# Low halves of the forms of x, copies of the first y and the orders of the first stage, in attention followed by two mixtures

**Trace summary.** How to read it: one execution, slowest core, us unless ns; L and a number is a source line. 1 busy time by engine, 2 the same in 40 slices (tenths; PEclk the granted TensorE clock), 3 DMA queues, 4 the chain that set the end, 5 groups by cost and what they waited for, 6 DMA issues and landing times.

```text
span 1157.3 us, 16598 instructions
## 1 busy us (share of the span) xinstructions
PE 1128.2 (97%) x6160; PEld 1028.6 (89%) x6160; DVE 712.4 (62%) x1102; ACT 306.6 (26%) x617; POOL 410.4 (35%) x516
## 2 busy tenths in 40 slices
PE   9996999999999879999999999999999999999998
PEld 7874899999999869999999999999999999999997
DVE  6868976666668875555555555555555555555555
ACT  5675321212123331112222111222221112222111
POOL 1576533433371554132242231322422314224210
PEclk9998899999999989999999999999999999999999
DMA  9630000000010001010010000100101001001012
GB/s 367 248 117 17 1 19 19 19 19 19 1 37 1 32 23 32 6 36 19 18 36 13 24 19 17 36 18 18 36 2 35 18 18 36 18 18 37 1 55 109
DMA packets 12603, 46.75 MB, mean 40 GB/s; under 512 B 1552, under 2 KB 1552, under 8 KB 11536
## 3 DMA queue, kind: packets, MB, share of 16 engines
q1 hardware_dynamic: 12560, 46.18, 11.3%
HBM read 41.46 MB, written 4.72 MB: 40 GB/s over the span
## 4 chain that ended last, share of the span: by engine, by line
PE 94%; DVE 3%; issue 1%; ACT 1%; DMA 0%; POOL 0%; DVEq 0%; POOLq 0%; ACTq 0%
PE bank L1103 31%; PE bank L1105 30%; PE bank L1104 30%; PE bank L1173 1%; PE bank L1132 1%; PE bank L1147 1%; PE bank L1331 1%; PE bank L1160 1%; DVE xf L818 1%; DMA u_raw<-in_exp_w 0%; DVE xf_raw L805 0%; DVE xf_raw L803 0%; DVE xf_raw L800 0%; DVE acc L942 0%; DVE rden L776 0%
## 5 line engine op out<-in xcount | busy, mean ns | idle before, releaser
L1103 PE MATMUL bank<-xf,uf 128*128 128x384 f32 x966 | 328.0, 340 | 15.4 <-ACT snap L518 5.9
L1105 PE MATMUL bank<-xf,uf 128*128 128x384 f32 x966 | 326.4, 338 | 0.0
L1104 PE MATMUL bank<-xf,uf 128*128 128x384 f32 x966 | 326.3, 338 | 0.0
L944 DVE SCALAR_TENSOR_TENSOR acc<-bank,pg,acc 128x512 f32<-128x512 f32 x270 | 202.7, 751 | 169.5 <-PE bank L1105 169.4
L555 ACT ACTIVATE hT<-bank 128x384 fp32r<-128x384 f32 x192 | 94.2, 491 | 516.3 <-DVE bank L916 446.3
L1103 PE MATMUL bank<-u,hT 128*128 128x512 f32 x576 | 224.5, 390 | 1.6 <-POOL u L371 1.4
L1105 PE MATMUL bank<-u,hT 128*128 128x512 f32 x576 | 225.0, 391 | 0.0
L1104 PE MATMUL bank<-u,hT 128*128 128x512 f32 x576 | 224.9, 390 | 0.0
L1103 PEld LDWEIGHTS bank<-xf,uf 128*128 128x128 f32 x966 | 183.8, 190 | 22.2 <-issue 15.8
L1104 PEld LDWEIGHTS bank<-xf,uf 128*128 128x128 f32 x966 | 184.0, 190 | 1.8
L1105 PEld LDWEIGHTS bank<-xf,uf 128*128 128x128 f32 x966 | 183.9, 190 | 0.0
(11 more groups left out here) (104 smaller groups left out, 1251.3 us busy)
## 6 DMA issues: line engine op xcount, KB each, us to landing
stage<-in_exp_w SPq DMA_DIRECT2D x16, 512.0 KB, 3.3
u_raw<-in_exp_w SPq DMA_DIRECT2D x16, 512.0 KB, 3.3
kT<-in_k SPq DMA_DIRECT2D x4, 1152.0 KB, 10.2
qb<-in_q SPq DMA_DIRECT2D x6, 768.0 KB, 7.3
out<-acc SPq DMA_DIRECT2D x18, 256.0 KB, 2.0
vb<-in_v SPq DMA_DIRECT2D x4, 1024.0 KB, 8.5
stage<-in_moe_w SPq DMA_DIRECT2D x8, 512.0 KB, 3.3
stage<-in_moe_w3t SPq DMA_DIRECT2D x4, 512.0 KB, 6.2
```

Of the source, the lines that this page charges most:

```text
L944: nc.vector.scalar_tensor_tensor(acc[:, tile, :], O_BANK[t % TT], scale, acc[:, tile, :], ALU.mult, ALU.add).then_inc(acc_added, 1)
L1103: nc.tensor.matmul(ps, w_hi_, x_hi_, start=start, stop=False, skip_group_check=onto)
L1104: nc.tensor.matmul(ps, w_hi_, x_lo_, start=False, stop=False, skip_group_check=onto)
L1105: return nc.tensor.matmul(ps, w_lo_, x_hi_, start=False, stop=stop, skip_group_check=onto)
```

**Starting point.**

| | before |
|---|---|
| median of 3 runs | 1158.01 us (1154.11 to 1158.81) |
| profiled execution, its own time | 1159.52 us |
| its span | 1157.3 us |
| mean granted clock of TensorE | 0.988 |
| TensorE busy | 1128.2 us (97%) |
| VectorE busy | 712.4 us (62%) |
| ScalarE busy | 306.6 us (26%) |
| GpSimd busy | 410.4 us (35%) |
| chain that ended last | PE 94%, DVE 3%, issue 1%, ACT 1% |

**Computes.**

```python
q_s = softmax(q, axis=-1)                 # max taken off, sum + 1e-9
k_s = softmax(k, axis=2)                  # over the 576 rows
kv  = einsum('bhsd,bhse->bhde', k_s, v)
x   = einsum('bhsd,bhde->bhse', q_s, kv)  # then laid out as 2304 x 512
y   = ((x @ w1) * (x @ w2)) @ w3 @ w_out  # 512 -> 1024 -> 1024 -> 512
p   = probs / (probs.sum(-1) + 1e-9)      # 2304 x 4
out = sum(p[:, e:e+1] * (relu(y @ W1[e]) @ W2[e]) for e in range(4))
```

**Patch.** The low halves of B11, B21 and B22 of pairs 0 and 1 are made on VectorE; those of pair 2 stay on GpSimd. The eight tiles of the first y of each pair are copied into `whole` by ScalarE (`mix_copy`) and no longer by VectorE. The sums of k with their reciprocal stand earlier in VectorE's list. The slot of each form in memory and what its writer waits for follow what was there before it (B22 is last). Output tiles go round the three banks without starting anew for each unit. The lists of all five engines in the first stage are in new orders. A few waits are new in the mixture.

```diff
-        B11, B21, B22, T1, T2, T3, T4 = range(7)
+        B11, B21, T1, T2, T3, T4, B22 = range(7)
...
-        def room_for_x_forms(engine, pb):
+        def room_for_x_form(engine, pb, form):
 
             if pb == 0:
                 engine.wait_ge(w_ready, KF)
             elif pb == 1:
+                if form == B11:
+                    engine.wait_ge(kt_ready, CHUNKS * (B - 1))
+                elif form in (B21, T1, T2):
+                    engine.wait_ge(kt_ready, CHUNKS * B)
+                if form == T2:
+                    engine.wait_ge(kv_ready, B - 1)
+                elif form in (T3, T4, B22):
+                    engine.wait_ge(kv_ready, B)
+            elif form in (B11, B21, T1):
+                engine.wait_ge(qt_ready, PAIRS * (NB - 2 + form))
+            elif form == T4:
                 engine.wait_ge(kv_ready, B)
             else:
-                engine.wait_ge(x_ready, NB * PAIRS)
+                engine.wait_ge(x_ready, PAIRS * (NB - 1 if form == T2 else NB))
+
+        X_USED = {B11: 2, B21: 4, T1: 6}
+
+        def x_for_form(engine, pb, form):
+            room_for_x_form(engine, pb, form)
+            engine.wait_ge(x_copied, 2 * PAIRS * pb + X_USED.get(form, 8))
...
@@ sync: loads
+            w_out(2)
             w3_piece(1)
-            w_out(2)
             w_out(3)
-            keys(0)
             w3_piece(2)
             queries(0)
-            values(0)
+            keys(0)
             w3_piece(3)
             queries(1)
+            w3_piece(4)
+            values(0)
+            w3_piece(5)
             keys(1)
-            w3_piece(4)
+            w3_piece(6)
             values(1)
-            queries(2)
-            w3_piece(5)
-            keys(2)
-            w3_piece(6)
-            queries(3)
-            values(2)
             w3_piece(7)
...
@@ gpsimd
             query_norm(5)
-            form_lo(0, B11)
-            form_lo(0, B21)
-            form_lo(0, B22)
-            form_lo(1, B11)
-            form_lo(1, B21)
-            form_lo(1, B22)
             form_lo(2, B11)
             form_lo(2, B21)
             form_lo(2, B22)
...
@@ scalar
+            def mix_copy(n, t0, t1):
+
+                _, pb = UNITS[n]
+                for t in range(t0, t1):
+                    act.wait_ge(mix_ready, MIX_TILES * n + t + 1)
+                    nc.scalar.activation(whole[pb][:, t // KD, t % KD, :], O_BANK[(MIX_TILES * n + t) % TT][:, 0:TB],
+                                         ACT.Copy).then_inc(mix_copied, 1)
...
@@ vector
+            def mix_c22(n):
+
+                if n:
+                    dve.wait_ge(g_lo, 2 * n)
+                c22_part(n + 1)
...
+            key_sum(3)
+            kv_scale(3)
             query_sum(5)
             t_form(0, T1)
             t_form(0, T2)
             t_form(0, T3)
-            key_sum(3)
-            kv_scale(3)
             t_form(0, T4)
+            form_lo(0, B11)
+            form_lo(0, B21)
             t_form(1, T1)
             t_form(1, T2)
+            t_form(1, T3)
+            a_first(0)
+            form_lo(0, B22)
...
@@ tensor: products of W, new places
-            w_part(0, 0, 2)
+            w_part(0, 0, 3)
             w_part(1, 0, 2)
-            w_part(0, 2, 4)
+            w_part(0, 3, 4)
             w_part(1, 2, 4)
-            w_part(2, 0, 2)
-            key_transpose(0, 0, 2)
-            w_part(2, 2, 3)
-            key_transpose(0, 2, 4)
-            w_part(2, 3, 4)
-            key_transpose(0, 4, 5)
+            w_part(2, 0, 4)
+            w_part(3, 0, 4)
+            w_part(4, 0, 1)
+            key_transpose(0, 0, 1)
+            query_transpose(0, 0, 3)
...
+            attend(4, 1)
+            query_transpose(5, 0, 1)
             mix_a11(0)
-            attend(4, 1)
-            query_transpose(5, 0, 4)
-            mix_s2(0)
+            query_transpose(5, 1, 4)
+            mix_a12(0)
             attend(5, 0)
-            mix_a12(0)
             attend(5, 1)
             mix_s1(0)
+            mix_a11(1)
+            mix_s2(0)
             mix_s3(0)
-            mix_a11(1)
+            mix_a12(1)
             mix_a22(0)
             mix_s4(0)
```

More of the change, by code:

```diff
@@ L147, in attention_then_two_mixtures @@
         x_ready, x_copied = sem("x_ready"), sem("x_copied")
-        t_raw = [sem(f"t_raw{i + 1}") for i in range(4)]
-        f_hi = [sem(f"f_hi{i}") for i in range(7)]
-        f_ready = [sem(f"f_ready{i}") for i in range(7)]
+        t_raw = [[sem(f"t_raw{pb}_{i + 1}") for i in range(4)] for pb in range(NPB)]
+        f_hi = [[sem(f"f_hi{pb}_{i}") for i in range(7)] for pb in range(NPB)]
+        f_ready = [[sem(f"f_ready{pb}_{i}") for i in range(7)] for pb in range(NPB)]
         u1_in, u2_in, u2_ready = sem("u1_in"), sem("u2_in"), sem("u2_ready")
@@ L208, in room_for_x_forms, with y_for_form, t_parts, mix_tile_taken @@
             elif pb == 1:
+                if form == B11:
[9 more added lines that the diff above has]
+            elif form == T4:
                 engine.wait_ge(kv_ready, B)
             else:
-                engine.wait_ge(x_ready, NB * PAIRS)
+                engine.wait_ge(x_ready, PAIRS * (NB - 1 if form == T2 else NB))
[3 more added lines that the diff above has]
+            engine.wait_ge(x_copied, 2 * PAIRS * pb + X_USED.get(form, 8))
+        def y_for_form(engine, pb, form):
+            engine.wait_ge(prod[USER[form]], LAST[pb] + 1)
+            engine.wait_ge(mix_added, MIX_TILES * (LAST[pb] + 1 - NPB))
+        def t_parts(pb, form):
+            if form == T1:
+                return quarter(pb, 1, 0), quarter(pb, 0, 0)
+            if form == T2:
+                return quarter(pb, 1, 1), xf_raw[pb][:, T1, LO]
+            if form == T3:
+                return quarter(pb, 1, 1), quarter(pb, 1, 0)
+            return quarter(pb, 0, 1), xf_raw[pb][:, T2, LO]
+        def mix_tile_taken(q):
+            return (mix_copied, q + 1) if q < MIX_TILES * NPB else (mix_added, q + 1 - MIX_TILES * NPB)
         def users_of(m):
@@ L252, in _ @@
             w_out(1)
+            w_out(2)
             w3_piece(1)
-            w_out(2)
             w_out(3)
-            keys(0)
             w3_piece(2)
             queries(0)
-            values(0)
+            keys(0)
             w3_piece(3)
             queries(1)
+            w3_piece(4)
+            values(0)
+            w3_piece(5)
             keys(1)
-            w3_piece(4)
+            w3_piece(6)
             values(1)
-            queries(2)
-            w3_piece(5)
-            keys(2)
-            w3_piece(6)
-            queries(3)
-            values(2)
             w3_piece(7)
             sp.dma_start(pr[:], probs).then_inc(probs_in, 16)
+            queries(2)
+            keys(2)
+            queries(3)
+            mix_piece(0)
+            values(2)
             keys(3)
             queries(4)
-            mix_piece(0)
             values(3)
@@ L360, in form_lo, with t_form @@
                 pb = u % NPB
-                pool.wait_ge(f_hi[form], u + 1)
+                pool.wait_ge(f_hi[pb][form], u // NPB + 1)
                 nc.gpsimd.tensor_tensor(xf[pb][:, form, LO], of_form(pb, form), xf[pb][:, form, HI].bitcast(F32),
-                                        ALU.subtract).then_inc(f_ready[form], 1)
+                                        ALU.subtract).then_inc(f_ready[pb][form], 1)
+            def t_form(u, form):
+                pb = u % NPB
+                y_for_form(pool, pb, form)
+                whole_, less = t_parts(pb, form)
+                nc.gpsimd.tensor_tensor(xf_raw[pb][:, form, LO], whole_, less, ALU.subtract).then_inc(t_raw[pb][form - T1], 1)
             def u2_rows(gi):
@@ L389, in _ @@
             weight_form(0, S1)
+            query_shift(4)
+            weight_form(0, S3)
+            query_norm(3)
             query_shift(5)
+            weight_form(0, A22)
             query_norm(4)
-            weight_form(0, S3)
-            weight_form(0, A22)
             weight_form(0, S4)
             query_norm(5)
-            form_lo(0, B11)
-            form_lo(0, B21)
-            form_lo(0, B22)
-            form_lo(1, B11)
-            form_lo(1, B21)
-            form_lo(1, B22)
             form_lo(2, B11)
@@ L552, in mix_end @@
                 gate_hi(n - 1, 1)
+                if n == NPB:
+                    mix_copy(n - 1, 0, MIX_TILES)
             def relu_hi(blk, j, th, ps):
@@ L590, in _ @@
             w3t_part(2)
-            exp_k(0, 0, 4)
             w_rows(1)
-            key_rows(0, 0)
+            w3t_part(3)
+            exp_k(0, 0, 1)
             exp_q(0)
-            key_rows(0, 2)
-            w3t_part(3)
-            key_rows(0, 4)
+            exp_k(0, 1, 2)
             w_rows(2)
             w3t_part(4)
+            exp_k(0, 2, 4)
             exp_q(1)
+            w_rows(3)
+            w3t_part(5)
+            key_rows(0, 0)
+            q_transposed(0, 0, 4)
+            key_rows(0, 2)
@@ L601, in _ @@
```

(242 more changed lines are left out.)

54 lines of the change are left out of this document (24 added, 30 removed).

**Effect.** Run time went down by 1.2%.

The changed kernel takes 1143.82 us (median of 4 runs, 1142.33 to 1145.10), beside 1157.88 us for the kernel before in the same comparison. The ratio is 0.9884, with a 95% interval of 0.9858 to 0.9911: 1.2% faster, which is 14.1 us between the medians and 13.4 us by the ratio.

A forecast was written before the change was run, and what follows sets the result against it. The prediction took TensorE as the bound, busy 1128.2 of 1157.3 us. Regaining 8.5 us of idle time and 3 us of clock, less 2.5 us lost early, gave 9 us net: 1149 us, between 1140 and 1158 us.

The forecast's parts named there:

- Idle time between attention and mixture: From 80 to 130 us TensorE idles 12.8 us; two thirds, 8.5 us, were taken as regained.
- The clock: From 80 to 130 us the granted clock is 0.83 to 0.70, costing 5 to 6 us; 3 us taken as regained.
- A loss in the first 80 us: New orders before 80 us use up products of W earlier and ask for keys later: 2.5 us lost.
- Sum: 8.5 us of idle time and 3 us of clock, less 2.5 us early: 9 us net, 1149 us.
- Stretching: Six low halves add 5.4 us to VectorE but take away 13 us of stretching beside GpSimd, 8 passes at 1.6 us.
- The addition for the k sums: VectorE's addition before the scaled kv was said to take 2.72 us because GpSimd's low halves ran beside it.
- The eight copies of the first y: Copies at 0.55 us each go from VectorE to ScalarE, said to lie on TensorE's waits between 80 and 130 us.
- The sums of k leave the path: Moving these VectorE sums was said to relieve waits between 80 and 130 us, the scaled kv's being 3.3 us.
- That risk's mechanism, late keys and values: Before 80 us TensorE starves without filler and the slow clock moves there: 1164 us; slower by over 0.5% given 0.09.

**Why the prediction came true, and where its sum was off.**

The main cause: VectorE made the forms that TensorE waited for, and it ran beside GpSimd's low halves, which stretched its passes from 0.95 to up to 2.6 us. The change takes six of those nine low halves off GpSimd. With this part alone on the old kernel, the time was 4.4 us shorter (1152.16 us, ratio 0.9962), and a mark early in the mixture (VectorE's one computation of the experts' shares, behind unit 4) came 5.8 us earlier, of 10.6 us for the whole change. That the cause is contention is shown by six useless GpSimd passes that were added to the changed kernel and for which no engine waits: VectorE's passes beside them took 2.2 us, the mark came 5.9 us later, and the ratio was 0.9972 in place of 0.9884 (10.2 us). The rest of the change counts too: going from the low halves alone to all parts on the old orders brought the mark 2.8 us forward (160.0 to 157.2 us), and the new orders another 2.0 us (to 155.2 us). Differences taken between two of the ratios are uncertain by 3.4 to 4.4 us each (an estimate from their intervals), and each mark is that of one execution.

The prediction had the place and the main mechanism right. Its 9 us net are close to the 10.6 us ahead of the mark in part by luck: a share of the idle time was taken by judgement, one wait was put down to the wrong GpSimd instruction, and errors of both signs fell together.

Point by point:

- Idle time between attention and mixture. I had taken 8.5 of 12.8 us as regained. Measured: from 80 to 135 us it fell from 12.8 to 6.1 us, so 6.7 us. The term was 1.8 us too large.
- The clock. I had taken 3 us. Measured: time at the lower clock fell from 17.0 to 6.8 us in the first 135 us. At half speed 10.2 us fewer are worth up to 5.1 us, and TensorE's busy time up to the mark, for the same 1123 matmuls, did fall by 5.1 us (149.88 to 144.83 us). This term was too small by 2 us. Less idle time came with a faster clock in the stretches behind it, most of all from 117 to 126 us, where a matmul came every 0.32 us before and comes every 0.17 us now except for 3.4 us.
- A loss in the first 80 us. I had taken 2.5 us. Measured: 4.2 us idle in place of 3.1, so 1.2 us (3.06 and 4.24 us unrounded).
- Sum: 6.7 + 5.1 - 1.2 = 10.6 us, which is what the mark shows, where I had 9. The measured 14 us go beyond it by what lies behind the mark, 4.0 us in this pair of profiles. The prediction had no term there. A kernel with only the low halves moved, and the same work there as before, took 984.9 us from the mark to the last tile, beside 988.3 us before and 984.3 us after. So 3.4 of the 4.0 us are a difference between two executions of the same work, and no run ties any of them to the change.
- Stretching: 8 passes at 1.6 us, so 13 us, for 5.4 us of added passes. The mechanism is right, and so are the durations (0.95 us alone, up to 2.6 us beside GpSimd), but the sum is too large. In the profile before, six VectorE passes of 768 elements run beside the six low halves, from 92.0 to 116.8 us, and are longer by 1.0 to 1.6 us each, 8.9 us together. In time the six low halves were worth 4.4 us alone and 5.7 us when undone in the new kernel (5.8 and 2.9 us at the mark). With this part alone on the old kernel TensorE still waited 2.9 us for the scaled kv and 5.0 us for low halves.
- The addition for the k sums, 2.72 us, was read as stretched by the low halves. This step was wrong: it ran beside the last division of q on GpSimd (87.90 to 91.37 us), and it took 2.72 us again with the low halves moved away. The division stays on GpSimd in the changed kernel.
- The eight copies of the first y, which go to ScalarE, were said to lie on the waits between 80 and 130 us. They did not: in the profile before, the first copy starts at 125.59 us, and the last of those waits ends at 120.4 us. They count in the new order. With them back on VectorE, spread in its list, the changed kernel lost 4.6 us (2.9 us at the mark), in blocks of eight 11.0 us (10.3 us). Before these runs I had expected 0 to 2 us, from slack that I read in the kernel before: there TensorE idled for only 0.39 us from 120 to 130 us, but at the lower clock for 6 us of it. In the new order TensorE makes a tile in 0.52 us, a copy costs VectorE 0.5 us, and the low halves of pair 2 are due at the same time.
- The sums of k leave the path. With the early sums in the old orders the wait of 3.3 us did go, but an idle time of 2.90 us came in its place in front of the first product of the mixture: the division of q now stretched the next VectorE pass to 3.18 us. The profile had shown one wait there; behind it stood another with nearly the same end.
- The orders stood only as a risk in the prediction. They are a gain: with the old orders and all else changed, the kernel lost 5.1 us (ratio 0.9928; 2.0 us at the mark). That risk's mechanism, late keys and values, shows in the first 80 us as 1.2 us and no more.

**What to carry to other kernels.**

When an elementwise pass on VectorE with both inputs in SBUF takes 2 to 3 times its usual duration, look at what GpSimd does beside it before counting instructions: moving GpSimd's part onto VectorE can make VectorE's other passes shorter. Match each stretched pass with the GpSimd instruction that runs in the same microseconds; here one of 2.72 us belonged to another instruction than the one that was moved. Before a wait is booked as gain, look for what would have made the same engine wait if it were gone; here a wait of 3 us for kv hid one of 2.9 us for a form. And undo a part in the new kernel as well as try it in the old one: copies whose relief no wait of the old profile showed were worth 4.6 us in the new order (2.9 us at the mark), and 11 us when put in VectorE's list as a block.

**What the runs showed of the hardware.**

- Contention between VectorE and GpSimd does not meet every instruction. A VectorE pass of 128 x 768 with two SBUF inputs took 2.2 to 2.6 us in place of 0.95 us beside GpSimd passes of the same kind. Passes with an input in PSUM kept their 0.55 us (at 110.23 us after, while GpSimd was in its low halves from 109.22 to 115.39 us), and a reduction over 1536 elements kept its 1.75 us (at 82.31 us beside a GpSimd pass of 2.77 us from 81.04 us).
- A tiny instruction is held up as well. The addition for the k sums over 128 x 4 took 2.72 us beside a GpSimd pass of 3.47 us that had started 0.8 us before it, ended 0.02 us behind that pass, and took 0.11 us in the changed kernel. It has one input only. The Trainium skill's page "SBUF — State Buffer", section "Who interferes with whom", lists `tensor_scalar` among the operations that can enter a mode which takes the shared ports; the 2.72 us fit that, though no run here isolates it.
- GpSimd pays too: a pass of 768 elements took 1.82 us with VectorE idle (at 108.46 us in the run with the low halves back on GpSimd), and 12.87 / 6 = 2.14 us each between VectorE's in the run with the added passes.
